# Fused attention and mixture of experts: first loads issued early, the first pair's split at the end of the bias stage, expert weights split in quarters

**Profile.** One profiled execution on the slowest core, in us unless ns is written; L12 is line 12 of the kernel. 1 busy time (PEld: TensorE's weight loads), 2 busy tenths in 40 slices (PEclk: granted clock), 3 DMA queues, 4 the chain that ended last, 5 costly groups with the idle time before them and its releaser, 6 DMA issues. The chain is left out here.

```text
span 725.7 us, 13847 instructions
## 1 busy us (share of the span) xinstructions
PE 657.4 (91%) x4323; PEld 525.1 (72%) x4323; DVE 377.1 (52%) x781; ACT 341.0 (47%) x705; POOL 196.4 (27%) x172
## 2 busy tenths in 40 slices
PE   4776799999999999999955799999999999999994
PEld 1222678888888888888735688888888888888883
DVE  4998465555555555555757632269523432222220
ACT  4896656666666666666530342267424422222221
POOL 3000344444444444445511011113211121111101
PEclk9998999999999999999985699999999999999998
DMA  3997814447544444444074824146411111111100
GB/s 81 209 226 168 180 33 99 99 99 203 111 98 99 99 99 98 98 99 98 16 252 159 304 86 146 43 159 252 146 43 43 36 44 43 43 43 43 43 0 1
DMA packets 68183, 77.04 MB, mean 106 GB/s; under 512 B 46767, under 2 KB 47279, under 8 KB 68144
## 3 DMA queue, kind: packets, MB, share of 16 engines
q1 hardware_dynamic: 63392, 64.58, 34.2%
q0 software_dynamic: 4080, 11.54, 4.9%
q10 hardware_dynamic: 672, 0.44, 0.2%
HBM read 69.06 MB, written 11.27 MB: 111 GB/s over the span
## 5 line engine op out<-in xcount | busy, mean ns | idle before, releaser
L791 DVE CUSTOM_DVE_ANT_0 sm<-ps_s,bias 128x576 f32<-128x576 f32 x128 | 91.7, 754 | 68.8 <-PE ps_s L1063 68.8
L611 ACT ACTIVATE sm<-sm,negmax 128x576 f32<-128x576 f32 x144 | 111.9, 778 | 7.0 <-DVE negmax L791 6.9
L1238 PE MATMUL ps_pv<-w2hi,hThi 128*128 128x512 f32 x200 | 80.5, 402 | 1.3 <-DVEq L980 1.3
L1000 DVE TENSOR_TENSOR hTlo<-ps_s,hThi 128x512 fp32r<-128x512 f32 x50 | 32.2, 686 | 95.1 <-ACT hThi L725 95.1
L1238 PE MATMUL ps_pv<-w2hi,hTlo 128*128 128x512 f32 x200 | 78.3, 392 | 0.0
L1238 PE MATMUL ps_pv<-w2lo,hThi 128*128 128x512 f32 x200 | 78.0, 390 | 0.0
L1134 PE MATMUL ps_pv<-pT,vt 128*64 128x320 f32 (+1 forms) x512 | 69.2, 410 | 4.3 <-DVE pT L814 0.6
L506 POOL CAST ksplit<-raw 128x1152 fp32r<-128x1152 f32 x15 | 17.2, 1146 | 204.8 <-DMA raw<-in_kq_dram 204.8
L1216 PE MATMUL ps_s<-w1hi,xThi 128*128 128x512 f32 x200 | 66.1, 412 | 7.2 <-DVE w1lo L967 3.7
L558 POOL DMA_INDIRECT out_dram<-ysb,sidx x25 | 26.7, 1070 | 153.0 <-ACT ysb L732 153.0
L717 ACT ACTIVATE hsb<-ps_s 128x512 f32<-128x512 f32 x25 | 14.9, 598 | 113.1 <-PE ps_s L1216 113.1
(11 more groups left out here) (180 smaller groups left out, 1279.0 us busy)
## 6 DMA issues: line engine op xcount, KB each, us to landing
w1raw<-in_moe_w_dram SPq DMA_DIRECT2D x18, 1024.0 KB
w2raw<-in_moe_w_dram SPq DMA_DIRECT2D x18, 1024.0 KB
raw<-in_kq_dram SPq DMA_DIRECT2D x32, 432.0 KB, 5.3
bias<-stage SPq DMA_DIRECT2D x32, 288.0 KB, 4.6
raw<-in_kq_dram SPq DMA_DIRECT2D x32, 128.0 KB, 5.1
vt<-in_v_dram SPq DMA_DIRECT2D x32, 128.0 KB, 2.5
tokens_dram<-xl SPq DMA_DIRECT2D x64, 64.0 KB, 1.7
bias_tail<-stage SPq DMA_DIRECT2D x4, 144.0 KB, 2.4
```

The lines of the kernel that those rows point to most:

```text
L611: nc.scalar.activation(probs, probs, ACT.Exp, scale=-1.0, bias=negmax[:, u % 2, hd:hd + 1], accum_out=sums[:, pr % 2, 2 * t + hd:2 * t + h ...
L791: nc.vector.tensor_tensor_reduce(sm[:, u % 2, S * hd:S * (hd + 1)].rearrange("p (a c) -> p a c", a=2), ps_s[:, hd, :, 0:HALF], bias.rearra ...
L1000: V.tensor_tensor(hTlo[:, 4 * i:4 * i + 4, :].rearrange("p k t -> p (k t)"), ps_s[:, 1, i, :], hThi[:, 4 * i:4 * i + 4, :].bitcast(F32).re ...
L1238: last = nc.tensor.matmul(ps_pv[:], h[:, f, :], w[:, f, :], start=f == 0 and h is hThi and w is w2hi, stop=f == KF - 1 and h is hTlo)
```

**Old kernel.**

| | before |
|---|---|
| time, median of 3 | 727.08 us |
| profiled execution, its time | 727.54 us |
| profiled execution, its span | 725.7 us |
| mean granted TensorE clock | 0.967 |
| busy: PE, DVE, ACT, POOL | 657.4, 377.1, 341.0, 196.4 us |
| bias stage | about 8 to 74 us |
| pairs of heads | about 74 to 403 us |
| tiles of experts | about 416 us to the end |

**Computes.**

```python
B, H, S, D = 4, 8, 576, 64; hidden = 32; E, F = 8, 1024
# attention with a relative bias made by a small network
scores = q @ k.T / sqrt(D)
x = (log1p(abs(i - j)) / log1p(max(i, 1)))[..., None]
bias = relu(x @ w1 + b1) @ w2                 # (S, S, H), the same for every batch
attn = softmax(scores + bias)                 # per batch and head
tokens = (attn @ v) as (B, S, H * D)
# mixture of experts, one expert for each token
logits = tokens @ w_gate; hold = sigmoid(tokens @ w_local) >= 0.5
e = previous token's expert if hold else argmax(logits)
out = softmax(logits)[e] * (relu(tokens @ ew1[e]) @ ew2[e])
```

**Change tried.**

- The small vectors `w1s` and `b1s` are loaded by GpSimd's queue, with a semaphore of their own, and not by ScalarE's ahead of its windows. GpSimd makes `ident` before `turn`.
- SyncE issues the first pair's q, k and v and the gates right behind the constants and not between the stores of the bias stage.
- ScalarE makes the first two hidden tiles before it handles `shift8`.
- VectorE splits the first pair behind its last hidden tile and not after step 33, the low half of k ahead of that of q; TensorE's first scores wait for the two separately. GpSimd's split of the second pair waits for this split and not for the last hidden tile. The clearing of two corners of `ps_pv` moves to the start.
- TensorE multiplies `ident` by itself 6, 4 and 5 times: before its first use of the constants, ahead of the bias steps and behind them. Nobody reads these products.
- The weights of the experts are split in four pieces for each matrix and not in two (`PIECES = 4`), and TensorE waits for each piece.

```diff
@@ -272,7 +274,7 @@
         dve_waited = sem("dve_waited")
         pool_waited = sem("pool_waited")
-        CONSTS = 16 * (G + G + 2)
+        CONSTS = 16 * (G + G)
         lead_pe = [hid_used, xT_turned, h_done, h_turned, y_done]
         lead_act = [bias_staged, xT_hi, h_relu0, hT_hi, y_scaled, w1_hi, w2_hi]
         lead_dve = [hid_ready, xT_lo, h_relu1, hT_lo, w1_lo, w2_lo]
...
@@ -377,6 +379,11 @@
                     c0 = P * r + D * half
                     nc.sync.dma_start(xall[b * S + P * FULL:(b + 1) * S, c0:c0 + D],
                                       xl[D * half:D * (half + 1), s, FULL, half, 0:D]).then_inc(x_saved[s], 16)
+            load_qk(0)
+            sp.wait_ge(zeroed, 10)
+            load_v(0)
+            for half in range(2):
+                load_gates(half)
             for m in range(STEPS):
                 sp.wait_ge(bias_staged, LEAD + m + 1)
...
@@ -389,15 +396,6 @@
                     nc.sync.dma_start(bias_tail[rows, :, :], stage[0::2, k, :]).then_inc(bias_stored[k], 16)
                     nc.sync.dma_start(bias_tail[odd, :, 0:P * FULL], stage[1::2, k, TAIL:S]).then_inc(bias_stored[k], 16)
                     nc.sync.dma_start(bias_tail[odd, :, P * FULL:S], stage[1::2, k, 0:TAIL]).then_inc(bias_stored[k], 16)
-
-                if m == 5:
-                    sp.wait_ge(zeroed, 10)
-                if 6 <= m < 6 + 3 * 2 * PARTS and m % 3 == 0:
-                    load_qk_part(0, (m - 6) // 3 // PARTS, (m - 6) // 3 % PARTS)
-                if m in (28, 29):
-                    load_v_half(0, m - 28)
-                if m in (31, 32):
-                    load_gates(m - 31)
             load_qk(1)
             load_v(1)
             def load_w1(b, i, e, skip):
...
@@ -455,19 +453,21 @@
         @block.gpsimd
         def _(pool):
             pool.sem_inc(y_left, LEAD)
+            nc.gpsimd.dma_start(w1s[:], w1c).then_inc(w1_small, 16)
+            nc.gpsimd.dma_start(b1s[:], b1c).then_inc(w1_small, 16)
             nc.gpsimd.memset(w2bd[:], 0.0).then_inc(zeroed, 1)
+            nc.gpsimd.memset(ident[:], 0.0).then_inc(zeroed, 1)
+            pool.wait_ge(zeroed, 2)
+            nc.gpsimd.affine_select(out=ident[:], in_=ident[:], compare_op=ALU.not_equal, fill=1.0,
+                                    base=0, pattern=[[-1, P]], channel_multiplier=1).then_inc(zeroed, 1)
             nc.gpsimd.memset(turn[:], 0.0).then_inc(zeroed, 1)
-            pool.wait_ge(zeroed, 2)
+            pool.wait_ge(zeroed, 4)
             for half in range(2):
                 c0 = HW * half
                 nc.gpsimd.affine_select(out=turn[:, :, c0:c0 + D], in_=turn[:, :, c0:c0 + D], compare_op=ALU.not_equal,
                                         fill=1.0, base=-D * half, pattern=[[0, PAIRS], [-1, D]],
                                         channel_multiplier=1).then_inc(zeroed, 1)
-            nc.gpsimd.memset(ident[:], 0.0).then_inc(zeroed, 1)
-            pool.wait_ge(zeroed, 5)
-            nc.gpsimd.affine_select(out=ident[:], in_=ident[:], compare_op=ALU.not_equal, fill=1.0,
-                                    base=0, pattern=[[-1, P]], channel_multiplier=1).then_inc(zeroed, 1)
             nc.gpsimd.memset(qhi[:, :, S:QB].bitcast(F32), 0.0).then_inc(zeroed, 1)
             nc.gpsimd.memset(qlo[:, :, S:QB].bitcast(F32), 0.0).then_inc(zeroed, 1)
...
@@ -525,20 +525,20 @@
                     nc.gpsimd.tensor_tensor(lpart[:], la, lb, ALU.add).then_inc(lsum, 1)
                     pool.wait_ge(lsum, b * (PAIRS - 1) + r)
                     nc.gpsimd.tensor_tensor(lg, lg, lpart[:], ALU.add).then_inc(logged, 1)
-            pool.wait_ge(hid_ready, LEAD + STEPS)
+            pool.wait_ge(qk_ready, 2)
             split_pair(1)
             for pr in range(NPAIR):
                 if pr + 2 < NPAIR:
                     split_pair(pr + 2)
                 if pr == NPAIR - 2:
-                    for i in range(2):
-                        pool.wait_ge(w1_in[0][i], 16)
-                        nc.gpsimd.tensor_copy(w1hi[:, 2 * i:2 * i + 2, :], w1raw[:, 2 * i:2 * i + 2, :]).then_inc(w1_hi, 1)
+                    for i in range(PIECES):
+                        pool.wait_ge(w1_in[0][i // 2], 16)
+                        nc.gpsimd.tensor_copy(w1hi[:, i, :], w1raw[:, i, :]).then_inc(w1_hi, 1)
                 if pr >= NPAIR - 2:
-                    i = pr - NPAIR + 2
-                    pool.wait_ge(w1_hi, LEAD + i + 1)
-                    nc.gpsimd.tensor_tensor(w1lo[:, 2 * i:2 * i + 2, :], w1raw[:, 2 * i:2 * i + 2, :],
-                                            w1hi[:, 2 * i:2 * i + 2, :].bitcast(F32), ALU.subtract).then_inc(w1_lo, 1)
+                    for i in range(2 * (pr - NPAIR + 2), 2 * (pr - NPAIR + 2) + 2):
+                        pool.wait_ge(w1_hi, LEAD + i + 1)
+                        nc.gpsimd.tensor_tensor(w1lo[:, i, :], w1raw[:, i, :], w1hi[:, i, :].bitcast(F32),
+                                                ALU.subtract).then_inc(w1_lo, 1)
                 gate_pair(pr)
...
@@ -579,24 +579,23 @@
         def _(act):
             for x in lead_act:
                 act.sem_inc(x, LEAD)
-            nc.scalar.dma_start(w1s[:], w1c).then_inc(consts_in, 16)
-            nc.scalar.dma_start(b1s[:], b1c).then_inc(consts_in, 16)
             for g in range(2, G):
                 load_window(nc.scalar, g)
+            act.wait_ge(bias_prep, 2)
+
+            def hidden(m):
+
+                act.wait_ge(hid_used, LEAD + m - 1)
+                nc.scalar.activation(hid[:, m % 2, JT - 1, :], window_of(m, JT - 1), ACT.Relu, bias=b1s[:],
+                                     scale=slope_of(m, JT - 1)).then_inc(hid_act, 1)
+            hidden(0)
+            hidden(1)
             act.wait_ge(shift_made, 1)
             nc.scalar.activation(shift8[0:G * H * (JT - 1), :], ps_x[0:G * H * (JT - 1), 0:1], ACT.Copy,
                                  scale=8.0).then_inc(shift_ready, 1)
             act.wait_ge(shift_ready, 2)
-            act.wait_ge(bias_prep, 2)
-
-            def hidden(m):
-
-                act.wait_ge(hid_used, LEAD + m - 1)
-                nc.scalar.activation(hid[:, m % 2, JT - 1, :], window_of(m, JT - 1), ACT.Relu, bias=b1s[:],
-                                     scale=slope_of(m, JT - 1)).then_inc(hid_act, 1)
-            hidden(0)
             for m in range(STEPS):
-                if m + 1 < STEPS:
+                if 1 <= m < STEPS - 1:
                     hidden(m + 1)
                 act.wait_ge(hid_used, LEAD + m + 1)
                 if m >= SLOTS:
...
@@ -680,14 +679,14 @@
                 if used is not None:
                     act.wait_ge(used, LEAD + k)
                     slot, loads = run
-                n = hi.shape[1] // 2
-                for i in range(2):
+                n = hi.shape[1] // PIECES
+                for i in range(PIECES):
                     if used is not None:
                         for b in range(2):
-                            act.wait_ge(raw_in_s[b][i], loads[b] * 16)
-                        src = rawt[:, bass.ds(slot * (2 * n) + n * i, n), :]
+                            act.wait_ge(raw_in_s[b][i // 2], loads[b] * 16)
+                        src = rawt[:, bass.ds(slot * (PIECES * n) + n * i, n), :]
                     else:
-                        act.wait_ge(raw_in_s[0][i], 16)
+                        act.wait_ge(raw_in_s[0][i // 2], 16)
                         src = rawt[:, n * i:n * (i + 1), :]
                     nc.scalar.copy(hi[:, n * i:n * (i + 1), :], src).then_inc(signal, 1)
...
@@ -752,7 +751,10 @@
         def _(dve):
             for x in lead_dve:
                 dve.sem_inc(x, LEAD)
+            nc.vector.memset(ps_pv[D:P, 0:TAIL], 0.0).then_inc(corners, 1)
+            nc.vector.memset(ps_pv[0:D, 2 * P + TAIL:2 * P + 2 * TAIL], 0.0).then_inc(corners, 1)
             dve.wait_ge(consts_in, CONSTS)
+            dve.wait_ge(w1_small, 32)
             nc.vector.tensor_scalar(slope[:, :, 0:NCOL - G + 1], rps[:, :, 0:NCOL - G + 1], w1s[:, 0:1], None, ALU.mult).then_inc(bias_prep, 1)
             nc.vector.memset(shift8[G * H * (JT - 1):P, :], 0.0).then_inc(shift_ready, 1)
...
@@ -768,19 +770,16 @@
                 nc.vector.tensor_copy(ksplit[:, 0], raw[:, 0, 0:2, :]).then_inc(hi_split, 1)
                 nc.vector.tensor_copy(qh, raw[:, 0, 2:4, :]).then_inc(hi_split, 1)
                 dve.wait_ge(hi_split, 2)
-                nc.vector.tensor_tensor(ql, raw[:, 0, 2:4, :], qh.bitcast(F32), ALU.subtract).then_inc(qk_ready, 1)
                 nc.vector.tensor_tensor(ksplit[D:P, 0], raw[D:P, 0, 0:2, :], ksplit[D:P, 0].bitcast(F32),
                                         ALU.subtract).then_inc(qk_ready, 1)
+                nc.vector.tensor_tensor(ql, raw[:, 0, 2:4, :], qh.bitcast(F32), ALU.subtract).then_inc(qk_ready, 1)
             for m in range(STEPS):
                 dve.wait_ge(hid_used, LEAD + m - 1)
                 for jt in range(JT - 1):
```

(63 more changed lines are left out.)

**Outcome.** The edit saved 1.5% of the run time.

The changed kernel takes 716.34 us, the median of 4 runs (715.85 to 716.44), against 727.04 us (726.13 to 727.16) before: a ratio of 0.9853, 95% interval 0.9838 to 0.9869, 10.7 us less. The profiled execution took 715.85 us with a span of 714.1 us, 11.6 us less than the 725.7 us of before. The profiled execution of before took 727.54 us, so that pair is 1 us further apart than the medians; what is read from the two traces may carry that much scatter. The trace of before also corrects two rows of its table of stages: the routing tables are done at 389.8 us, and the first tile of experts begins its matmuls at 398.96 us, not at about 416 us.

A forecast was written before the change was run, and what follows sets the result against it. VectorE was taken to pace the bias stage. A first sum 5.5 us sooner (0.8, 0.9 and about 3.8), 1.3 for the second pair and 1.8 for experts gave 8.6 us, so 718.5 us, range 714.5 to 722.5.

The forecast's parts named there:

- constants (the last table) land earlier: Start of the bias stage: the last table's transfer no longer queues behind two small vectors, so constants land about 0.8 us sooner.
- slow matmuls of the first steps: Start of the bias stage: identity products keep TensorE at work, removing about 0.9 of VectorE's 0.97 us wait for cold matmuls.
- split behind the last hidden tile: End of the bias stage: the first pair's split runs under the last matmuls, winning about 3.8 us of idle time.
- second pair's wait: TensorE's 2.00 us wait for the second pair's split: loads follow an earlier last store, winning 1.3 us.
- expert stage, second tile: TensorE's one wait for new expert weights, 3.7 us: pieces of half the size should halve it, winning 1.8 us.
- the smaller pieces bring nothing at the later changes of expert: Later changes of expert: TensorE did not wait there, so smaller weight pieces were forecast to gain nothing.

**Why the prediction was right, and which terms were off.**

The kernel got faster by 10.7 us in the medians, 727.04 to 716.34 us, and the forecast was 8.6 us, 718.5 us. The direction held and the total came near, but partly by luck, as errors went in opposite directions: gains that were not forecast or sized too small (1.7 + 2.4 + 1.1 us) outweighed one that did not come (1.3 us) and smaller ones that fell short. The main cause of the outcome is that three stalls of the pipeline went: VectorE's split of the first pair in the middle of the bias steps (3.9 us), a wait of TensorE for new expert weights with the low clock behind it (4.2 us), and stores of the bias stage held up by loads between them (1.7 us). The profiled spans differ by 11.6 us, and they split up like this:

| term | forecast, us | from the two traces, us |
|---|---|---|
| constants (the last table) land earlier | 0.8 | 0.38 (7.56 to 7.18 us) |
| slow matmuls of the first steps | 0.9 | 0.6 (VectorE's gaps 0.97 + 0.36 + 0.16 to 0.54 + 0.36) |
| gaps in the middle of the bias stage | none | 1.7 |
| split behind the last hidden tile | 3.8 | 3.9 |
| second pair's wait | 1.3 | 0.0 (2.00 and 1.98) |
| expert stage, second tile | 1.8 | 4.2 (13.78 to 9.57) |
| expert stage, ahead of and in the first tile, and from the second to the fourth | none | 1.1 |
| from the fourth tile of experts to the end | none | -0.3 |

The sum closes, but two small terms that cancel are left out of it: the first tile of hidden units took 0.4 us longer after the change, and gaps of under 0.06 us between tiles got 0.3 us less.

*Constants.* The forecast took the 0.97 us that the last table is issued earlier almost in full. In the changed kernel it gave 0.38 us, as the transfer took longer to land, and a slower first tile of hidden units took that back: at 11.4 us both kernels had done the same six tiles. In three other executions, of kernels that differ only behind the start, VectorE began 0.72 to 0.81 us sooner than before, and in one without the identity products 0.35 us. So 0.8 us was within what comes up, and 0.38 us is one draw. With the first pair's loads back between the stores VectorE began 0.60 us sooner, so these loads are not shown to hold the table up. The two small vectors took 3.9 and 4.4 us from issue to landing on GpSimd's queue, against 2.8 and 2.9 us on ScalarE's, but they did not come last. The Trainium skill says in "DMA: Bandwidth & Descriptors", "Issuing engines are not separate DMA queues", that transfers issued from different engines run on the same DMA engines, so that spreading them saves issue time only. That agrees with the runs: the issue moved by 0.97 us, and the arrival by no more than that, 0.35 to 0.81 us.

*Identity products.* TensorE multiplies the identity by itself, for nobody to read, ahead of its first steps. The forecast was that this keeps it fast through them and wins 0.9 us. They do it in some executions: of six traces with products, the first 16 matmuls of the bias stage took 1.18 us in two, and there VectorE did not wait at the start at all, which is more than the forecast 0.9 us. In the changed kernel they took 1.72 us (the clock had risen, and fell to 0.50 at 10.7 us), and in three traces 2.15 us, as before. In the one trace without products VectorE waited 0.97 + 0.36 us, against 0.54 + 0.36 us in the changed kernel. But without any product the kernel took 713.56 us (ratio to before 0.9827, 0.9805 to 0.9849, against 0.9853, 0.9838 to 0.9869, with them). So the products gain at the start in some executions, and no gain from them in the whole time is shown. The Trainium skill, "TensorE: Matmul & The Clock Gate", "What's actually happening", says that the number of matmuls run at the low clock differs from run to run of one kernel; the spread from 1.18 to 2.15 us, in kernels with the same work for TensorE up to there, agrees.

*Loads out of the stage.* This term was missing: four gaps of VectorE in the middle of the bias stage, 1.71 us, went. The forecast took VectorE as the only limit of the bias stage and did not ask what the waits of ScalarE for its stage buffers, 2.4 us, would become once the loads no longer ran between the stores. With the loads put back alone, the last hidden tile ended 3.1 us later and the kernel took 720.02 us (ratio 0.9895, 0.9861 to 0.9929), though one of four executions took 715.7 us. With the loads between the stores the transfers are busy nearly all the time, with a DMA share (mean busy share of the transfer engines) of 0.91 to 1.04 from 20 to 65 us before and about 0.73 to 0.88 after, and a store of 288 KB takes 4.6 us to land in the median instead of 3.2 us.

*The split.* The forecast was that the split of the first pair, behind the last hidden tile, runs under the last matmuls and wins 3.8 us. The mechanism was right and so was the size. From the start of the split to the first sum it was 75.29 - 63.36 = 11.93 us before, 3.03 us of it the two last steps, and 4.97 us after: 3.9 us. With the split put back alone the kernel took 721.43 us (ratio 0.9940, 0.9918 to 0.9961), and the same stretch was 3.57 us longer than in the changed kernel. One part of it went unnamed: behind its idle 4.53 us TensorE ran the last two steps at a granted clock of 0.50 (1.2 GHz; 1.00 is 2.4 GHz), in 4.07 us, where the changed kernel needs 1.18 us for each, 1.7 us less for the two. How the 3.9 us divide between idle time and clock was not isolated.

*The second pair.* This step failed. The forecast was that its loads, issued behind the last store, gain against the sums. They did by issue: 2.08 us ahead of the first sum (of scores and bias, on VectorE) instead of 0.44 us. But GpSimd began its split of that pair 8.34 us behind the first sum (77.05 - 68.71), as before (83.64 - 75.29 = 8.35), so TensorE waited as long. What counts is when the loads land, and they took 10.42 us from the first issue instead of 8.79 us. Before, the transfer engines were almost idle from 69.4 to 74.4 us, with a share of 0.16, as no step was done during the split and little was left to store; after, they had a share of 1.01 from 66.7 to 74.4 us. With the second pair's loads issued ahead of all stores, the wait went and the stage up to the routing tables took 311.1 instead of 314.5 us. That run as a whole took 719.16 us, because the loads then held up the first stores, and the bias stage was 6.3 us longer. So the wait hangs on the landing; where else the loads could go at no cost was not tried. That the last stores made the landing slow is an inference: without identity products the same loads, issued behind the same stores, took 8.83 us and TensorE did not wait, and the cause is open.

*Expert weights.* The direction was right and the size was off: the forecast was that pieces of half the size halve TensorE's one wait for new weights, 3.71 us, and it did go to 1.78 us, 1.9 us less. It did not see that the long wait cost a second time. Behind it the granted clock was 0.50 and a pair of matmuls took 1.05 us; behind the short one the clock was 1.00 and a pair took 0.62 us. That is 8.13 against 5.58 us for the same tile, 2.5 us (2.3 us of them up to VectorE's next work on it, so that the stretch got 4.2 us shorter). Two runs bear this out. With the weights in two pieces again the kernel took 720.34 us (ratio 0.9924, 0.9907 to 0.9940), with the wait of 3.71 us and the slow matmuls back. With two pieces and identity products in the wait the tile took 5.57 instead of 7.93 us; that kernel took 719.73 us, not clearly less than without the products, as they ran 1.40 us past the arrival of the weights. That the smaller pieces bring nothing at the later changes of expert held: from the fourth tile to the end it was 280.0 us before and 280.3 us after.

The 1.1 us ahead of and in the first tile and from the second to the fourth were not isolated. From the routing tables to VectorE's first work on hidden units of the experts it took 16.2 to 17.6 us over the eight traces, shorter where the clock rose sooner (12.1 us behind the tables in the shortest, 14.8 to 15.0 us in the three longest), so most of the first part is scatter and no effect of the change.

The three parts undone one at a time (weights in quarters, loads out of the stage, place of the split) left 5.7, 6.0 and 4.6 us of the 10.7 us, each against the before of its own call. That makes 5.0 + 4.7 + 6.1 = 15.8 us lost, more than the whole. The parts are not additive, and the single executions scatter by up to 5 us (715.7 to 720.6 us with the loads put back), so the table above goes by traces. It has one execution for each kernel. The move of the small vectors to GpSimd's queue and the new order on ScalarE were not undone by themselves.

**What to carry to other kernels.**

- Price a wait of the matmul engine twice: the idle time, and what the matmuls behind it take at the clock that is granted then. Here 3.71 us of waiting cost another 2.4 to 2.5 us, and shortening it to 1.78 us won both. The length of the wait alone does not decide it: behind a wait of 2 us for the second pair of heads the granted clock was 1.00 before the change and 0.50 after it.
- Work of the pacing engine that the next stage needs first belongs behind its last item, where the other engines still have work, and not between the items. A load belongs neither between stores that free a scarce buffer nor ahead of them in such amounts that the first stores wait: the first pair's loads ahead won 1.7 us, the second pair's as well lost 6.3 us in the bias stage. Look at more than one execution: with the loads between the stores one of four was as fast as without.
- A load that is issued earlier has not landed earlier; count from issue to first use, with what shares the transfer engines.

**What was not expected of the hardware.**

- The same 16 matmuls at the start of the bias stage took 1.18, 1.72 or 2.15 us in kernels in which TensorE has the same work up to there, the same identity products included. Filling gaps with matmuls did not set the clock reliably at the start; in the one trace where it was done in the middle of a busy stage it did (0.62 us a pair behind 5.52 us of products).
- Behind the same wait of TensorE, 2.00 us before the change and 1.98 us after it, the same matmuls ran once at a granted clock of 1.00 and once at 0.50 (four transposes in 0.60 and 1.06 us).
- The granted clock can't be read at the very start: from 10 to 14 us it is shown as 1.00 before the change, while the matmuls there took 4.07 us for 32, about 127 ns each, and later ones 1.18 us for 16, 74 ns each. After the change it is shown as 0.50 from 10.7 to 14 us, over matmuls as slow as those. At the start the durations decide.
- Loads of the same pair, issued in the same order behind the last store, took 8.8 us from the first issue to the start of the split that needs them in two traces (before, and without identity products) and 10.2 to 10.6 us in five (the changed kernel, and with the weights in two pieces, the same with products in the wait, the loads put back, or the split put back).
